# Recurrence and mixers in one kernel: other order of loads and ticks in the opening, keys split in fewer copies

### What does this kernel compute?

```python
def _attn_ref(r, k, v, w, a, b):                       # (4, 8, 768, 40) each
    for t in range(S):
        y[:, :, t] = np.einsum('bhd,bhde->bhe', rt, state)
        Sa = np.einsum('bhde,bhe->bhd', state, at)
        state = state * wt[:, :, None, :] - np.einsum('bhd,bhe->bhde', Sa, bt) + np.einsum('bhd,bhe->bhde', vt, kt)

def _moe_ref(x, w_gate, wq, wk, wv, wo):               # x (4, 768, 320), 4 experts, Hd = 64
    # for each expert e: causal softmax(q k^T / 8) v wo[e]; the two experts with the largest x @ w_gate are weighted and added

def _moe2_ref(x, w_tok1, w_tok2, w_ch1, w_ch2):        # d_tok = 256, d_ch = 1536
    h = np.maximum(xt @ w_tok1, 0.0) @ w_tok2
    u = x + h.transpose(0, 2, 1)
    h2 = np.maximum(u @ w_ch1, 0.0) @ w_ch2
    return u + h2
```

### What was edited?

The opening: `hm` is the first load behind `ones_at`; the keys of group 3, the unit matrices (now from a 32 x 32 tensor of their own) and the decays of group 3 are loaded ahead of the ticks, and the masks of r of units 0 and 1 behind the stored matrices; units 11 to 15 are prepared at tick -3 in place of tick -10; ACT masks the small unit of the next tick before it evicts that of this one, and zeroes `carry` first. On PE a wait for a count that was already waited for is not issued again. In the mixers the query and key products are issued right behind the scores, one of them two steps and several one step or more earlier; for batches 1 to 3 ACT writes only one copy of the keys' high part and POOL the other, and DVE writes the low part in one half alone, each part as soon as its high part is there; the other half of `kl` is zero.

```diff
-    late = {-LEAD + 10: (11, 16), 0: (16, 19), 1: (19, 22), 2: (22, 25), 3: (25, 28)}
+    late = {-3: (11, 16), 0: (16, 19), 1: (19, 22), 2: (22, 25), 3: (25, 28)}
...
+            sp.dma_start(hm[:, :], hm_d).then_inc(hm_in, 16)
             load_decay(0)
             load_keys(0)
-            sp.dma_start(hm[:, :], hm_d).then_inc(hm_in, 16)
...
-                sp.dma_start(invs[:, :, :], id_d[0:C, 0:C].partition_broadcast(P)).then_inc(mats_in, 16)
+                sp.dma_start(invs[:, :, :], eye_d.partition_broadcast(P)).then_inc(mats_in, 16)
...
+            load_keys(3)
+            load_unit_matrices()
+            load_decay(3)
             for k in ticks:
-                if k == -LEAD + 8:
-                    load_unit_matrices()
-                if live(k + 2):
+                if k >= 0 and live(k + 2):
                     load_rmask(k + 2)
-                if i == 0 and PW <= q < NG:
+                if i == 0 and PW + 1 <= q < NG:
                     load_decay(q)
-                if i == 0 and 3 <= q < NG:
+                if i == 0 and 4 <= q < NG:
                     load_keys(q)
...
                         load_matrices(0, matrix(2 * PER), B * H)
+                        load_rmask(0)
                         load_values(0)
                         load_vtok(0)
+                        load_rmask(1)
...
         def _(pool):
-            pool.wait_ge(hm_in, 16)
...
+            reached = {}
+            def until(signal, count):
+                if reached.get(signal.name, 0) < count:
+                    reached[signal.name] = count
+                    pe.wait_ge(signal, count)
...
+            zero(carry[:, :, :].rearrange("p x e -> p (x e)"))
             for k in range(-LEAD - 1, NUNIT + 3):
...
+                if k < -1:
+                    for f in small_units(k + 1):
+                        mask_small(f)
                 for f in small_units(k):
...
-                for f in small_units(k + 1):
-                    ...
+                if k >= -1:
+                    for f in small_units(k + 1):
+                        mask_small(f)
...
     def qk_fills(j):
-        at = {2: ("q", 0, 0), 3: ("k", 0, 0), ATT - 1: ("q", 0, 1), ATT + 1: ("k", 0, 1),
+        at = {1: ("q", 0, 0), 2: ("k", 0, 0), 3: ("k", 0, 1), ATT - 1: ("q", 0, 1),
               ATT + 6: ("q", 1, 0), ATT + 10: ("k", 1, 0), ATT + 12: ("q", 1, 1), ATT + 14: ("k", 1, 1)}
...
+        def own_half(x, el):
+            return 0 if x == "q" else el
...
         def _(pool):
...
+            for s in dup_pos:
+                _, a, x, pair, h = s
+                hs = slice(h * HALF, (h + 1) * HALF)
+                for el in range(2):
+                    pool.wait_ge(qk_hi, 2 * qk_pos[s] + el + 1)
+                    m = nc.gpsimd.tensor_copy(kh[(1 - el) * HD:(2 - el) * HD, el, hs], f(kh[el * HD:(el + 1) * HD, el, hs]))
+                m.then_inc(doubled, 1)
...
             def qk(a, x, pair, h):                                  # ACT
                 for el in range(2):
-                    for top in range(1 if x == "q" else 2):
-                        m = cp(dst[top * HD:(top + 1) * HD, el, :], o[el * HD:(el + 1) * HD, 0:HALF], ACT.Copy)
-                m.then_inc(free_a, 1)
+                    to = own_half(x, el)
+                    m = cp(dst[to * HD:(to + 1) * HD, el, :], o[el * HD:(el + 1) * HD, 0:HALF], ACT.Copy)
+                    if x == "k" and a == 0:
+                        m = cp(dst[(1 - to) * HD:(2 - to) * HD, el, :], o[el * HD:(el + 1) * HD, 0:HALF], ACT.Copy)
+                    m.then_inc(qk_hi, 1)
+                act.wait_ge(qk_hi, 2 * qk_pos["qk", a, x, pair, h] + 2)
+                act.sem_inc(free_a, 1)
...
+                        cp(kl[HD:P, :, :], ident[HD:P, 0:1].unsqueeze(2).to_broadcast([P - HD, 2, S]), ACT.Copy, scale=0.0).then_inc(cast, 1)
...
             def qk(a, x, pair, h):                                  # DVE
-                o = drain(("qk", a, x, pair, h))
+                o = bank[r_pos["qk", a, x, pair, h] % RING2]
                 for el in range(2):
-                    for to in ((1,) if x == "q" else (0, 1)):
-                        ...
+                    fr = own_half(x, el)
+                    dve.wait_ge(qk_hi, 2 * qk_pos["qk", a, x, pair, h] + el + 1)
+                    m = v.tensor_tensor(lo[to * HD:(to + 1) * HD, el, hs], o[el * HD:(el + 1) * HD, 0:HALF],
+                                        f(hi[fr * HD:(fr + 1) * HD, el, hs]), ALU.subtract)
                 m.then_inc(free_v, 1)
...
                     if a < B and 0 <= n + 1 < NU:
                         scores(a, n + 1)
+                    if a < B:
+                        for x, pair, h in qk_fills(j):
+                            qk(a, x, pair, h)
                     if m >= 0:
                         for x in mlp_turns(j):
...
-                        for x, pair, h in qk_fills(j):
-                            qk(a, x, pair, h)
```

More of the change, by code:

```diff
@@ L398, in bank @@
                     if prev in a_pos:
-                        pe.wait_ge(free_a, a_pos[prev] + 1)
+                        until(free_a, a_pos[prev] + 1)
                     else:
-                        pe.wait_ge(free_v, v_pos[prev] + 1)
+                        until(free_v, v_pos[prev] + 1)
                 return rot[i % RING]
             def from_v(step):
-                pe.wait_ge(free_v, v_pos[step] + 1)
+                until(free_v, v_pos[step] + 1)
             def from_a(step):
-                pe.wait_ge(free_a, a_pos[step] + 1)
+                until(free_a, a_pos[step] + 1)
             def cols(t, rows, n, w):
@@ L417, in small @@
                 o = bank(("N", f))
-                pe.wait_ge(amn_ready, f + 1)
+                until(amn_ready, f + 1)
                 for c in range(CPB):
@@ L428, in turn @@
                 o = cols(bank(("TR", a)), P, 4, R)
-                pe.wait_ge(scaled, a + 1)
+                until(scaled, a + 1)
                 for x in (KEY, BVEC, AVEC):
@@ L458, in values @@
                 if m_ % (UB) == 0:
-                    pe.wait_ge(vtok_in[u % 2], (u // 2 + 1) * 16)
+                    until(vtok_in[u % 2], (u // 2 + 1) * 16)
                 for j in range(HEADS[g]):
@@ L468, in solve @@
                 if g % PER == 0:
-                    pe.wait_ge(tinv_in[g // PER], (u + 1) * CPB * 16)
+                    until(tinv_in[g // PER], (u + 1) * CPB * 16)
                 for j in range(HEADS[g]):
@@ L484, in moves @@
                 R, nh, hd = RW[g], HEADS[g], RMAX * g
-                pe.wait_ge(chain_free, chain_base(m_))
+                until(chain_free, chain_base(m_))
                 from_a(("TA", m_))
@@ L504, in advance @@
                     return
-                pe.wait_ge(chain_free, chain_base(s) + 1 + c)
+                until(chain_free, chain_base(s) + 1 + c)
                 mm(cbank[0:R, c, P:P + R], phi[0:R, s % 2, c, 0:R], state(s, c), start=False, stop=True,
@@ L515, in turn_states @@
                 o = cols(rot[pos["ST", s] % RING], R, CPB, R)
-                pe.wait_ge(chain_free, chain_base(s) + CPB - 1 + last)
+                until(chain_free, chain_base(s) + CPB - 1 + last)
                 for c in range(CPB - 1, CPB) if last else range(CPB - 1):
@@ L571, in _ @@
                 if k == 0:
-                    pe.wait_ge(consts_in, 3 * 16)
+                    until(consts_in, 3 * 16)
                 if k == 2:
-                    pe.wait_ge(zeroed, 2)
+                    until(zeroed, 2)
                 if live(a):
@@ L619, in zero, with mask_small @@
                 cp(t, hm[:, 0:1].to_broadcast(list(t.shape)), ACT.Copy, scale=0.0).then_inc(zeroed, 1)
+            def mask_small(f):
+                u, g = unit(f)
+                R, nh = RW[g], HEADS[g]
+                act.wait_ge(scaled, f + 1)
+                if f >= PF:
+                    act.wait_ge(full, pos["N", f - PF] + 1)
+                for j in range(nh):
+                    last = cp(amaskn[0:R, f % PF, j, :], pack1[0:R, f // PER % P1, f % PER, AVEC, :], ACT.Copy, scale=hm[0:R, j:j + 1])
+                last.then_inc(amn_ready, 1)
+            zero(carry[:, :, :].rearrange("p x e -> p (x e)"))
             for k in range(-LEAD - 1, NUNIT + 3):
@@ L897, in mixers @@
                 fills.append(("s", a, n + 1))
+            if a < B:
+                fills += [("qk", a, x, pair, h) for x, pair, h in qk_fills(j)]
             if m >= 0:
@@ L935, in mixers @@
     r_pos = {s: n for n, s in enumerate(ring)}
+    qk_pos = {s: n for n, s in enumerate([s for s in fills if s[0] == "qk"])}
+    dup_pos = {s: n for n, s in enumerate([s for s in fills if s[0] == "qk" and s[2] == "k" and s[1] > 0])}
     with ExitStack() as ctx:
@@ L1083, in _, with until @@
             mm, tr = nc.tensor.matmul, nc.tensor.transpose
+            reached = {}
+            def until(signal, count):
+                if reached.get(signal.name, 0) < count:
```

(28 more changed lines are left out.)

35 lines of the change are left out of this document (11 added, 24 removed).

### What did one profiled run look like?

How to read it: one execution, slowest core, us unless ns; L and a number is a source line. 1 busy time by engine, 2 the same in 40 slices (tenths; PEclk the granted TensorE clock), 3 DMA queues, 4 the chain that set the end, 5 groups by cost and what they waited for, 6 DMA issues and landing times.

```text
span 1307.2 us, 30682 instructions
## 1 busy us (share of the span) xinstructions
PE 1157.9 (89%) x11950; PEld 1003.6 (77%) x11950; DVE 656.2 (50%) x1788; ACT 482.1 (37%) x1403; POOL 328.6 (25%) x552
## 2 busy tenths in 40 slices
PE   2179999999999999997768988999889998899998
PEld 0157888888888888877556877888878887789898
DVE  7675666666665455443663344533445424444211
ACT  4343444444444233324442333433344333433211
POOL 4247748449485471000620000000000000000000
PEclk9968999999999999996789989999899998999999
DMA  7563373463633413132211000010000010000000
GB/s 152 139 140 92 82 165 100 112 155 96 148 109 80 111 46 87 49 87 75 65 70 37 1 1 11 11 44 4 1 11 11 2 47 1 11 1 11 11 11 21
DMA packets 124928, 78.72 MB, mean 60 GB/s; under 512 B 92684, under 2 KB 117252, under 8 KB 124788
## 3 DMA queue, kind: packets, MB, share of 16 engines
q1 hardware_dynamic: 124788, 76.76, 23.0%
HBM read 62.58 MB, written 14.16 MB: 59 GB/s over the span
## 4 chain that ended last, share of the span: by engine, by line
PE 42%; DVE 6%; ACT 5%; issue 2%; DMA 0%; SPq 0%; ACTq 0%; DVEq 0%
PE bank L1025 21%; PE ybank L1025 10%; PE bank L1170 3%; ACT qks L1307 2%; DVE qks L1427 2%; PE bank L1155 2%; PE sbank L1144 2%; PE sbank L1145 1%; DVE mx L1462 1%; PE ybank L1246 1%; ACT probs L1320 1%; DVE h L1481 1%; ACT h L1327 1%; DVE on L1475 1%; PE bank L1183 0%
## 5 line engine op out<-in xcount | busy, mean ns | idle before, releaser
L1025 PE MATMUL bank<-us,wc 128*128 128x256 f32 x1152 | 163.1, 297 | 1.3 <-DVE h L1481 1.3
L1025 PEld LDWEIGHTS bank<-us,wc 128*128 128x128 f32 x1152 | 153.8, 203 | 3.6 <-DVE h L1481 2.0
L1025 PE MATMUL ybank<-wc,h 128*128 128x320 f32 x864 | 149.3, 321 | 0.0
L1481 DVE SCALAR_TENSOR_TENSOR h<-bank,h 128x512 fp32r<-128x512 f32 x72 | 49.8, 691 | 189.4 <-ACT h L1327 189.4
L1025 PEld LDWEIGHTS ybank<-wc,h 128*128 128x128 f32 x864 | 132.9, 195 | 0.2
L1320 ACT ACTIVATE probs<-sbank,nm 128x128 f32<-128x128 f32 (+5 forms) x84 | 53.3, 634 | 163.2 <-DVE nm L1463 163.2
L729 DVE SCALAR_TENSOR_TENSOR stt<-cbank,total,bd 120x120 f32<-120x120 f32 (+1 forms) x198 | 67.1, 339 | 60.6 <-PE cbank L506 50.5
L1427 DVE TENSOR_TENSOR qks<-bank,qks 64x384 fp32r<-64x384 f32 x96 | 53.3, 555 | 73.4 <-ACT qks L1307 72.6
L384 POOL TENSOR_TENSOR invs<-invs,outer 128x31 f32<-128x31 f32 (+15 forms) x155 | 86.4, 557 | 12.1
L1327 ACT ACTIVATE h<-bank 128x512 fp32r<-128x512 f32 x72 | 43.0, 597 | 119.0 <-PE bank L1025 116.7
L379 POOL TENSOR_TENSOR outer<-mats,invs 128x31 f32<-128x31 f32 (+15 forms) x155 | 81.2, 524 | 21.9 <-DMA invs<-in_ident 12.5
(11 more groups left out here) (152 smaller groups left out, 2633.0 us busy)
## 6 DMA issues: line engine op xcount, KB each, us to landing
pack<-in_em SPq DMA_DIRECT2D x17, 720.0 KB, 6.5
rmask<-in_rz SPq DMA_DIRECT2D x60, 180.0 KB, 2.6
pack<-in_em SPq DMA_DIRECT2D x60, 120.0 KB, 2.3
decay<-in_wz SPq DMA_DIRECT2D x17, 255.0 KB, 3.4
vtok<-in_vn SPq DMA_DIRECT2D x6, 640.0 KB, 5.0
probs<-x_scratch SPq DMA_DIRECT2D x4, 960.0 KB, 5.3
out<-yst SPq DMA_DIRECT2D x24, 160.0 KB, 1.9
x_scratch<-ystage SPq DMA_DIRECT2D x60, 60.0 KB, 1.6
```

Source lines behind the costliest of these rows:

```text
L1025: m = nc.tensor.matmul(o, l, rr, start=first and n == 0, stop=last and n == len(pairs) - 1)
L1481: v.scalar_tensor_tensor(h2[:, i % 3, 1, :, :], o, 0.0, f(h2[:, i % 3, 0, :, :]), ALU.max, ALU.subtract)\
```

### How long did it take before?

| what | before |
|---|---|
| median of 3 runs | 1299.51 us |
| profiled execution | 1309.0 us, its span 1307.2 us, mean granted clock 0.95 |
| PE busy | 1157.9 us (89%) |
| PE weight loads busy | 1003.6 us (77%) |
| DVE busy | 656.2 us (50%) |
| ACT busy | 482.1 us (37%) |
| POOL busy | 328.6 us (25%) |
| DMA read, written | 62.58 MB, 14.16 MB |

### What happened to the run time?

Run time went down by 4.4%.

The changed kernel takes 1246.51 us (median of 4 runs, 1243.43 to 1248.44) against 1303.05 us of the kernel before in the same comparison: ratio 0.9564, 95% interval 0.952 to 0.9607, 56.5 us less. The forecast started from a median of 1299.5 us for the kernel before. The profiled execution of the kernel before took 1309.0 us and that of the changed kernel 1243.43, each on the far side of its median, so that differences read from the two traces add up to 65.6 us (8.9 in the opening, 6.3 in the recurrence, 50.4 in the mixers) and not to 56.5.

What follows compares the result with a forecast made beforehand. A serial chain bounds the opening, PE the recurrence and, with stops at hand-overs, the mixers. 9 + 23 + 2 - 5.5 = 28.5 us, plus some 4 for other hand-overs: 1299.5 - 32.5 = 1267 us, range 1250 to 1285.

Steps and rivals of the forecast that it cites:

- The opening, 9 us: Opening, to about 97 us, set by a serial chain: earlier masks, loads and inversion were to save 9 us in all.
- The mask of the next unit ahead of the eviction: Opening, small matrices: ACT masking the next unit first cuts about 0.4 us from each of 11 units, 4 us.
- The head mask `hm` loaded first: Opening: POOL's first operation waited for hm, so loading it first was to save 2 us.
- only the stored matrices hold the inversion: Opening: early keys end POOL's 11.2 us wait, units 11 to 15 follow unit 0, leaving DVE's inversion only the stored matrices.
- Fewer waits of PE in the recurrence, 2 us: Recurrence: PE issuing fewer waits brings little, since the array is busy nearly all the time; 2 us.
- Stops before the scores, from 27.0 us to 4: Mixers: PE's 27.0 us of waits for DVE's subtractions before the scores fall to about 4, saving 23 us.
- the price of the stops: Mixers: removed waits before the scores were credited with their own length, 23 us, with no gain in clock.
- some 4 us for other hand-overs: Other hand-overs shorten with lighter ACT and DVE, some 4 us.
- What the change gives back: Mixers: 5.5 us lost again, 1.5 for a new zeroing on ACT and about 1 per batch for x evictions.
- The zeroing on ACT: Mixers: a new zeroing on ACT gives back 1.5 us.
- The wait for the evictions of x: Mixers: this wait gives back about 1 us for each of four batches.
- The strongest way to the other side: Mixers: POOL's copies slow DVE, ACT's channel evictions come late, new stops drop the clock: 1303 us; 0.09 within 1%, 0.02 slower.

### Why was the prediction wrong?

The main cause of the outcome: the splitting of queries and keys into a high and a low part stood on TensorE's path at the hand-overs to the scores, and the change took it off, by two means. DVE's subtractions begin when half of ACT's copies of a product are there and not behind the last (22.4 us, 1291.30 to 1268.93, with the old copies and the old order), and there are two copies and two subtractions for a product of keys and not four and four (33.1 us, 1268.93 to 1235.81, in the old order). Each of the two taken alone out of the changed kernel costs less, 9.8 and 11.9 us: PE's waits before the scores, 27.0 us with both old, come back only to 8.6 and 11.9 us, from 2.0. The third part of the mixers' change, the earlier place of the products, cost 10.7 us on top (1235.81 to 1246.51), of which the traces show 5.0 in the mixers; with the old copies it saved 10.5. With all three put back, and the new opening kept, the kernel took 1291.30 us and its mixers showed the old waits and the old clock. The remaining 12 us, up to the 1303.05 of the kernel before, are those of the opening and of PE's fewer waits. Taken out of the changed kernel one by one these two cost 7.0 and 1.7 us; about 3 us stay unassigned, which is less than the spread of the runs.

The steps of the prediction (1267 us, range 1250 to 1285; measured 1246.51):

- **The opening, 9 us: right in its sum, wrong in two of its parts.** The inversion of the small matrices began 10.2 us sooner, the first solve 8.8 and the first output 8.9; with the old opening put back the whole kernel lost 7.0 us. The mask of the next unit ahead of the eviction did what was said: 4 us were forecast for it, and the products of the small units took 3.9 us less from first to last. The head mask `hm` loaded first was to give 2 us and gave none: POOL's first operation began at 8.46 us (8.12 before), since it then waited for DVE, whose first scan began 0.9 us later than before. The keys asked for early did take away POOL's wait of 11.2 us, but not so that "only the stored matrices hold the inversion": DVE's own scans for units 11 to 15 stand before it, without a wait from 22 us on.
- **Fewer waits of PE in the recurrence, 2 us:** with all waits issued again the median was 1.7 us higher, within the spread of the runs, so that the runs neither show this gain nor refute it.
- **Stops before the scores, from 27.0 us to 4: right in mechanism,** they fell to 2.0 us.
- **The term that failed is the price of the stops.** The sum counted a stop at its own length. It has a second part: behind a stop of three to five microseconds TensorE ran for some microseconds at the lower clock level. Of the 50.4 us that the mixers became shorter between the two traces, 22.1 were this: 633.8 us of busy time fell to 611.7 with the same 4496 matmuls, at a clock of 0.98 and not 0.94. The prediction named the clock only as a danger, from new stops, and gave the removed ones no credit. The experiment that put six stops back and nothing else shows it from the other side: 21.2 us more idle time, 10.6 us more busy time, and 30.7 us in the median.
- **The idle time itself was mis-sized as well.** For the mixers the sum had 23 us before the scores and 4 for other hand-overs, less 5.5 that the change gives back, 21.5 us; the traces have 28.3. The prediction took one line of the waits, the one that names the subtractions. The same long turns of subtractions also kept DVE from the maxima, and so ACT from the exps, for which PE waited 10.4 us before and 2.4 after; "some 4 us for other hand-overs" was too little.
- **What the change gives back was sized right in one place and too low in another.** The zeroing on ACT took 1.48 us. The wait for the evictions of x was to grow by 4 us and grew by 9.8, from 2.7 to 12.5, since the first product of queries now follows directly on the turns of x that it reads; with the products in their old places it was 4.4. The earlier order was taken for a part of the gain, and once the splitting is light the kernel is faster without it.
- **The strongest way to the other side didn't come:** POOL's copies (503 ns each) left DVE's subtractions at 556 ns, and the clock rose.

In sum, 32.5 us were forecast and 56.5 measured. By the medians the opening and PE's fewer waits gave 11.8 us, where 11 were forecast, and the mixers 44.8 (1291.30 to 1246.51), where 21.5 were. The traces of that pair split the mixers' gain into 19.7 us of busy time at the low clock, for which the sum had no term and which is the greater part of the error, and 27.4 us of idle time, 5.9 more than the sum had. That the total of the opening came out right, with a part of 2 us that was not there, is in part luck.

Left open: how much of the 10.7 us between the medians with the products in the old and the new places is the order's, as the mixers' traces differ by 5.0 us and 3.6 us lie ahead of the first output, where the code is the same.

### What carries over to other kernels?

Where TensorE is the limit, price each stop of some microseconds at more than its length: compare busy time for the same count of matmuls between windows with and without stops, and put the difference into the sum. When one engine copies a result and a second works on the copies, hand it over piece by piece before you move it to another place in the schedule. A reorder that helps a slow hand-over can hurt once the hand-over is fast, so measure the parts of a joined change apart. When a wait is taken away, look in the new trace for what the engine waits for next: here `hm` came earlier and gave nothing, because POOL then waited for DVE to about the same time.

### What did the runs show of the hardware?

- A stop of 3.25 us was followed by 6 us at a granted clock of 0.59, one of 4.79 us by 4 us at 0.59, and then by 1.00; six added stops made the same matmuls 10.6 us slower. The shorter waits of 2.1 to 2.2 us for x were followed by this at times: three stand in each of six traces with the products in their new places, and behind one of the three, not the same one in each, the clock fell to 0.50 for some 3 us, while it stayed at 1.00 behind the other twelve. With DVE's subtractions held back until all copies were there, three waits of 1.90 us before the scores were each followed by such a stretch as well.
- The clock at the opening's end varies between kernels with the same opening: the first staged output came at 87.6 to 91.6 us in seven traces of kernels whose loads, work and order up to there are the same. In the earliest the granted clock of 80 to 90 us was 0.86, in the changed kernel (91.2 us) 0.59.
- The unit matrices from a tensor of 32 x 32 of their own, in place of a corner of a 128 x 128 one, took 24,575 packets under 512 bytes out of the whole (92,684 to 68,109) at the same 76.76 MB. The median time to land of the four loads in the recurrence (100 to 590 us) fell from 7.4 to 4.9 us; with the old opening and the old tensor put back it was 7.4 again, with 92,684 small packets. The Trainium skill, DMA: Bandwidth & Descriptors, Specifications, gives 512 bytes as the least transfer for line rate; these runs agree in direction.
